# Reordering the prologue of a fused gated-attention and two-MLP kernel, and loading the range-check data in two rounds

### What is the reference?

```python
def _attn_ref(q, k, v, alpha):
    state = np.zeros((B, H, D, D))
    for t in range(S):
        state = alpha[:, :, t, :, None] * state + np.einsum('bhd,bhe->bhde', k[:, :, t], v[:, :, t])
        y[:, :, t] = np.einsum('bhd,bhde->bhe', q[:, :, t], state)

def _moe_ref(x, w_gate, w_val, w_out, rms_g):
    rms = np.sqrt(np.mean(x * x, axis=-1, keepdims=True) + 1e-06)
    xn = x / rms * rms_g
    g = xn @ w_gate
    silu = g * (1.0 / (1.0 + np.exp(-g)))
    return silu * (xn @ w_val) @ w_out

def _moe2_ref(x, domain_probs, w1, w2):
    p = domain_probs / (domain_probs.sum(-1, keepdims=True) + 1e-09)
    for e in range(E):
        out += p[:, e:e + 1] * (np.maximum(x @ w1[e], 0.0) @ w2[e])
```

### Which lines change?

In the prologue six keep-running products (`F 6`) go; the transposes of pair 3 stand ahead of `Y 1`; `YC` is gone and ScalarE copies y at `Y`; VectorE's read of the verdict (`ND 0`) comes before its copy of y (`YD 3`) and the square; and `CA 2`, `CA 3` move from behind the first value product to before `R 0`, so that four waits for them fall away. Behind the prologue the six later parts of alpha are loaded in two rounds of three into half of the room, the second round after three parts have been checked, and the checks stand at six places (11, 13, 14, 19, 20, 21), not two at each of 6, 12 and 18. The queue's wait for the second verdict comes before the loads of probabilities and of alpha, k and q of block 2, not after them.

```diff
--- before.py
+++ after.py
@@ -218,9 +218,9 @@
         acc = x2
         r_first = x2[:, NQ * KT * TQ - TQ:NQ * KT * TQ]
         assert spare_at[0] <= NQ * KT * TQ - TQ
-        LATER = APARTS - 2
-        part_range = x2[:, 0:LATER * AW].rearrange("p (n x) -> p n x", n=LATER)
-        assert LATER * AW <= NQ * KT * TQ - TQ
+        ROUND = 3
+        part_range = x2[:, 0:ROUND * AW].rearrange("p (n x) -> p n x", n=ROUND)
+        assert ROUND * AW <= NQ * KT * TQ - TQ and APARTS == 2 + 2 * ROUND
         prob_flat = prob[:, :, :].rearrange("p t e -> p (t e)")
         acc = x2
         r_first = x2[:, NQ * KT * TQ - TQ:NQ * KT * TQ]
@@ -423,14 +423,15 @@
 
 
         FIRST = [(name, int(f)) for name, f in
-                 (step.split() for step in ("F 10", "C 0", "T 0", "T 1", "TK 0", "F 6", "TQ 0", "TK 1", "TQ 1", "F 5",
-                                            "M 0", "M 1", "E 0", "S 0", "KS 0", "E 1", "C 1", "S 1", "KS 1", "T 2",
-                                            "KV 0", "ST 0", "KV 1", "YC 0", "T 3", "Y 0", "ST 1", "TK 2", "TQ 2",
-                                            "Y 1", "YC 1", "TK 3", "TQ 3", "M 2", "M 3", "S 2", "KS 2", "KV 2",
-                                            "ST 2", "S 3", "KS 3", "KV 3", "W 0", "Y 2", "YC 2", "ST 3",
-                                            "SQ 1", "SQ 2", "YD 3", "SQD 3", "ND 0", "N 0", "XS 0", "SS 0", "R 0"))]
+                 (step.split() for step in ("F 10", "C 0", "T 0", "T 1", "TK 0", "TQ 0", "TK 1", "TQ 1", "F 5", "M 0",
+                                            "M 1", "E 0", "S 0", "KS 0", "E 1", "C 1", "S 1", "KS 1", "T 2",
+                                            "KV 0", "ST 0", "KV 1", "T 3", "Y 0", "ST 1", "TK 2", "TQ 2",
+                                            "TK 3", "TQ 3", "Y 1", "M 2", "M 3", "S 2", "KS 2", "KV 2",
+                                            "ST 2", "S 3", "KS 3", "KV 3", "W 0", "Y 2", "ST 3",
+                                            "SQ 1", "SQ 2", "ND 0", "YD 3", "SQD 3", "N 0", "XS 0", "SS 0", "CA 2",
+                                            "CA 3", "R 0"))]
         assert NP == 4
-        RANGE_AT = (STEP, 2 * STEP, 3 * STEP)
+        RANGE_AT = (11, 13, 14, 19, 20, 21)
         FIRST_ORDER = [PAIR_ORDER[f] for f in range(1, NP)]
 
         def events():
@@ -441,8 +442,6 @@
             yield "G", 0, 0
             yield "C", 1, 0
             yield "V", 0, 0
-            yield "CA", 0, NP - 2
-            yield "CA", 0, NP - 1
             for i in range(NQ):
                 for f in range(FT):
                     last = f == FT - 1
@@ -461,8 +460,7 @@
                             for step, pair in AT.get(3 * f + sub, []):
                                 yield step, i + 1, pair
                         if i == 0 and 3 * f + sub in RANGE_AT:
-                            for c in range(2):
-                                yield "E", 0, 2 + 2 * RANGE_AT.index(3 * f + sub) + c
+                            yield "E", 0, 2 + RANGE_AT.index(3 * f + sub)
                         if 3 * f + sub == STEP * NP + 1 and i + 2 < NQ:
                             yield "C", i + 2, 0
                         if 3 * f + sub == 3 * (FT - 2) + 2 and i + 2 < NQ:
@@ -530,10 +528,12 @@
 
             def load_alphas(n):
 
-                c, home = CHECKED[n], part_range[:, n - 2, :]
+                c, home = CHECKED[n], part_range[:, (n - 2) % ROUND, :]
                 if n == 2:
                     sp.wait_ge(s_y, NP)
                     sp.wait_ge(s_st, NCH * NP)
+                elif n == 2 + ROUND:
+                    sp.wait_ge(s_exc, 2 + ROUND)
                 if c < 4:
                     hs = slice((c - 2) * H // 2, (c - 1) * H // 2)
                     src = alpha[0, hs, TQ:2 * TQ, :].rearrange("h (p t) d -> p h (t d)", p=P)
@@ -587,17 +587,16 @@
                 if n == NPIECE // 2 + 2:
                     fill_holes(1)
                 load_piece(n)
-                if 4 <= n < 7:
-                    load_alphas(2 * n - 6)
-                    load_alphas(2 * n - 5)
+                if n == 5 or n == 8:
+                    for c in range(ROUND):
+                        load_alphas((2 if n == 5 else 2 + ROUND) + c)
+            sp.wait_ge(s_wild, 2)
+            with sp.If(sp.value_load(wild[0:1, 2:3])):
+                serve_steps()
             sp.dma_start(prob[:, :, :], probs.rearrange("(t p) e -> p t e", p=P)).then_inc(s_prob, 16)
             for i in range(2, NQ):
                 next_a(i)
                 next_kq(i)
-                if i == 2:
-                    sp.wait_ge(s_wild, 2)
-                    with sp.If(sp.value_load(wild[0:1, 2:3])):
-                        serve_steps()
                 next_v(i)
                 fill_holes(i)
             def load_w1(pair):
@@ -839,7 +838,7 @@
         def _(act):
             def check_range(c):
 
-                part = half_range[:, c, :] if c < 2 else part_range[:, c - 2, :]
+                part = half_range[:, c, :] if c < 2 else part_range[:, (c - 2) % ROUND, :]
                 if c == 0:
                     act.wait_ge(s_const, CONST_BIAS)
                 if c < 2:
@@ -881,7 +880,7 @@
                     act.wait_ge(s_kt, u + 1)
                     wait_two(act, s_kv, i, f)
                     act.copy(k_sm, banks[2][:, 0:NCH * R].rearrange("p (c r) -> p c r", c=NCH)).then_inc(s_ks, 1)
-                elif name == ("Y" if i else "YC"):
+                elif name == "Y":
                     y_bank = own_of(i, f)[6]
                     act.wait_ge(s_y, u + 1)
                     n = PAIR_ORDER[f]
@@ -1129,8 +1128,6 @@
                     dve.tensor_scalar(held, part, MID - HALF, MID + HALF, ALU.max, ALU.min).then_inc(s_clamp, 1)
                 elif name == "T":
                     dve.wait_ge(s_ta, u + 1)
-                    if (i, f) == (1, 0):
-                        dve.wait_ge(s_st, NCH * NP)
                     dec, k_dm, q_dm, _, _, banks, _ = own_of(i, f)
                     for c in range(NCH):
                         at = slice(c * CH, (c + 1) * CH)
@@ -1517,9 +1514,7 @@
                             if i and f == 0:
                                 pe.wait_ge(s_rinv, i)
                             wait_two(pe, s_sm, i, f, 2)
-                        if which == 1 and (i, f) == (1, 0):
-                            pe.wait_ge(s_st, NCH * NP - 1)
-                        elif which == 1:
+                        if which == 1:
                             wait_two(pe, s_st, i, f, NCH)
                         if which == 2 and i:
                             pe.wait_ge(s_wild, 1)
@@ -1640,8 +1635,6 @@
                         last_out(i)
                         continue
                     wait_lower(pe, n)
-                    if n == 0:
-                        pe.wait_ge(s_st, NCH * NP)
                     if i == 0:
                         pe.wait_ge(s_wlo, piece_of(f, "out"))
                     for m in range(KT):
```

### Where does the old version spend its time?

One profiled execution on the slowest core, in us unless ns is written; L12 is line 12 of the kernel. 1 busy time (PEld: TensorE's weight loads), 2 busy tenths in 40 slices (PEclk: granted clock), 3 DMA queues, 4 the chain that ended last, 5 costly groups with the idle time before them and its releaser, 6 DMA issues.

```text
span 692.0 us, 10741 instructions
## 1 busy us (share of the span) xinstructions
PE 682.9 (99%) x3987; PEld 632.3 (91%) x3987; DVE 463.6 (67%) x820; ACT 266.1 (38%) x484; POOL 330.4 (48%) x417
## 2 busy tenths in 40 slices
PE   7999999999999999999999999999999999999998
PEld 7689999999999999998899999999999999999997
DVE  6876657555566543217978777877787778777876
ACT  4425533223522343226534433444344434443430
POOL 5479661111111215773394577457745774577200
PEclk9999999999999999999999999999999999999999
DMA  9997390008102001000011110111011101100003
GB/s 152 167 189 197 80 164 0 9 2 109 29 3 76 1 1 46 1 0 24 1 47 46 46 45 2 46 47 46 1 46 46 46 1 47 45 24 1 23 1 137
DMA packets 72230, 34.56 MB, mean 50 GB/s; under 512 B 53872, under 2 KB 71664, under 8 KB 72176
## 3 DMA queue, kind: packets, MB, share of 16 engines
q1 hardware_dynamic: 71728, 33.85, 22.1%
q10 hardware_dynamic: 448, 0.00, 0.0%
HBM read 30.89 MB, written 2.36 MB: 48 GB/s over the span
## 4 chain that ended last, share of the span: by engine, by line
PE 93%; DVE 3%; issue 1%; POOL 1%; SPq 1%; DVEq 0%
PE out_ps L1450 13%; PE out_ps L1451 13%; PE out_ps L1452 13%; PE hid_ps L1443 7%; PE hid_ps L1445 7%; PE hid_ps L1444 7%; PE at_ps L1697 5%; PE at_ps L1696 5%; PE at_ps L1695 4%; PE hid_ps L1696 2%; PE hid_ps L1697 2%; PE hid_ps L1695 2%; PE at_ps L1528 2%; PE at_ps L1542 2%; PE at_ps L1574 1%
## 5 line engine op out<-in xcount | busy, mean ns | idle before, releaser
L1326 DVE SCALAR_TENSOR_TENSOR x<-out_ps,prob,x 128x384 f32<-128x384 f32 x180 | 110.3, 613 | 57.7 <-PE out_ps L1452 57.7
L1451 PE MATMUL out_ps<-early_r,late_r 128*128 128x384 f32 x384 | 129.4, 337 | 0.0
L1452 PE MATMUL out_ps<-early_r,late_r 128*128 128x384 f32 x384 | 129.3, 337 | 0.0
L1450 PE MATMUL out_ps<-early_r,late_r 128*128 128x384 f32 x384 | 129.0, 336 | 0.0
L728 POOL TENSOR_TENSOR hid_lo<-act_sb,hid_hi 128x384 fp32r<-128x384 f32 x44 | 44.9, 1019 | 163.1 <-ACT hid_hi L950 163.1
L1000 ACT COPY late<-at_ps 128x512 f32<-128x512 f32 x105 | 61.8, 588 | 101.8 <-PE at_ps L1697 98.7
L1292 DVE TENSOR_TENSOR act_sb<-hid_ps,act_sb 128x384 f32<-128x384 f32 x48 | 26.6, 554 | 80.2 <-PE hid_ps L1445 80.2
L1450 PEld LDWEIGHTS out_ps<-early_r,late_r 128*128 128x128 f32 x384 | 72.1, 188 | 6.1 <-DVE x L1326 0.2
L1451 PEld LDWEIGHTS out_ps<-early_r,late_r 128*128 128x128 f32 x384 | 72.0, 188 | 5.6
L1452 PEld LDWEIGHTS out_ps<-early_r,late_r 128*128 128x128 f32 x384 | 72.1, 188 | 0.0
L950 ACT CAST hid_hi<-act_sb 128x384 fp32r<-128x384 f32 x48 | 24.6, 513 | 97.3 <-DVE act_sb L1292 97.3
(11 more groups left out here) (297 smaller groups left out, 1620.4 us busy)
## 6 DMA issues: line engine op xcount, KB each, us to landing
stage<-in_moe_w_dram SPq DMA_DIRECT2D x32, 384.0 KB, 3.7
stage<-in_moe_w_out_dram SPq DMA_DIRECT2D x4, 576.0 KB, 4.3
out_dram<-x SPq DMA_DIRECT2D x12, 192.0 KB, 1.9
stage<-in_moe_w_gate_dram SPq DMA_DIRECT2D x8, 216.0 KB, 4.2
stage<-in_moe_w_val_dram SPq DMA_DIRECT2D x8, 216.0 KB, 4.1
a_tm<-in_alpha_dram SPq DMA_DIRECT2D x9, 192.0 KB, 4.3
k_tm<-in_k_dram SPq DMA_DIRECT2D x9, 192.0 KB, 5.3
q_tm<-in_q_dram SPq DMA_DIRECT2D x9, 192.0 KB, 5.2
```

Source lines behind the costliest of these rows:

```text
L1326: dve.scalar_tensor_tensor(out=a, in0=part, scalar=p, in1=a, op0=ALU.mult, op1=ALU.add).then_inc(s_acc, 1)
L1450: pe.matmul(dst, ah, bh, start=first, stop=False)
L1451: pe.matmul(dst, ah, bl, start=False, stop=False)
L1452: return pe.matmul(dst, al, bh, start=False, stop=last)
```

### What were the times without the change?

| | before |
|---|---|
| time, median of 3 runs | 693.85 us (693.79 to 694.15) |
| the profiled execution's own time | 693.79 us |
| its span in the trace | 692.0 us |
| TensorE matmuls busy | 682.9 us (99% of the span) |
| VectorE busy | 463.6 us (67%) |
| ScalarE busy | 266.1 us (38%) |
| GpSimd busy | 330.4 us (48%) |
| the granted TensorE clock | full in all 40 slices |

### Faster or slower?

Change in run time: +0.7%.

The changed kernel takes 698.84 us (median of 4 runs, 698.36 to 699.27), beside 693.94 us of the kernel before on the same chip: a ratio of 1.007, 95% interval 1.0052 to 1.0088, or 4.9 us more. The profiled execution took 698.88 us, its span is 697.2 us. The forecast was 694.1 us.

What follows compares the result with a forecast made beforehand. TensorE was taken to bound all behind 45 us, VectorE the prologue's end. Updates 1.1 less read 0.4 make 0.7 us; TensorE's 0.42 us wait shrinks to 0.1, net +0.3 to +0.4: 694.1 us, range 693.4 to 695.2.

Steps and rivals of the forecast that it cites:

- starve something: Behind the first 45 us, TensorE busy in every slice: new order of alpha loads and checks gains nothing, can only starve.
- The rival by weights: Follow-up rival, behind the prologue: second round of alpha loads delays last weight pieces; new places alone 693.9 us; no chance given.
- The warm-up products: Prologue: the keep-running products that go were beside VectorE's own work; no cost given.
- The state updates: Prologue, pairs 2 and 3, between xn_lo and Newton steps: about 1.1 us, no idle time; net +0.3 to +0.4 us.
- the moved register read: Prologue, VectorE: 0.56 us read ahead of the copy of y leaves the chain; xn_lo starts about 0.4 us earlier.
- the prologue's share of the sum: First scaled gate and second gate product 0.7 us later, TensorE's 0.42 us wait shrinks to 0.1; net +0.3 to +0.4 us.
- The late loads: Block 2's alpha, loaded after second verdict, holds VectorE's clamp; without slack TensorE stalls 1.5 to 2 us, 696.0 us.
- an estimated slack of 0.6 us: Block 2: estimated room for alpha, which takes 4.3 us to land, before its late arrival stalls TensorE.
- The later copy of y for pair 0: Prologue: pushes the DMA queue back by some 1.5 us, which later weights seem to bear.

### Why was the prediction wrong?

**The main cause was not priced at all.** The changed kernel takes 4.9 us more, and 3.1 of them come from where ScalarE does the six later range checks. With the new places of the checks as the only change to the kernel before, it took 697.0 us, not 693.87; with the old places and loads of the checks put back, the changed kernel took 695.72 us, not 698.84. The step that failed: the prediction said that behind 45 us, where TensorE is busy in every slice, the new order of loads and checks can gain nothing and can only starve something, and then looked for starvation by data alone, by loads and weights. The engine time of a check stood at nothing in its sum. A check (a square and a relu with a sum) is 1.6 us of ScalarE, and two in a row are 3.1 us. In the kernel before they ran while ScalarE waited anyway for VectorE's scan and reciprocal. In the changed kernel two of them stand ahead of a silu whose input is ready: the silu starts at 93.00 us for an input that was there at 90.18. VectorE, which multiplies by that silu before it masks the scores, waits 3.4 us, ScalarE's copy of k comes last, and TensorE waits 0.89 us at 79.86 and 1.30 us at 95.99.

The page "Perfetto Trace Analysis" of the Trainium skill (Per-engine timelines, Tensor Engine Instruction) says that ScalarE, VectorE and GpSimd take their instructions strictly in order. By that rule a check that is early in the list delays every silu behind it, however ready; the trace agrees, with 2.8 us between the gate's arrival and the silu's start.

**A steadier spread is not a cheaper one.** Six places, not three, look gentler. But places 13 and 14 have no ScalarE work between them, nor 19 and 20, so that these stay pairs. They moved from a hole of some 4 us in ScalarE's work to a gap of 0.26 us between a cast and a silu. The one check whose new place is in a hole, at place 11, cost nothing: with the places alone changed, TensorE was 0.12 us behind the kernel before on one side of it and 0.13 us on the other.

**The rival by weights was not the cause of that step.** The second round of loads does hold the queue: the last gate piece was issued at 79.32, not 69.93 us, and was split at 87.64, not 79.91. TensorE waited 0.35 us once, at 92.86, for the lower half of a hidden tile, which GpSimd made only after that split. The new places without any second round cost the same 3.1 us.

**The warm-up products: the step failed.** Six products that only keep TensorE running were called harmless to lose, as they ran beside VectorE's own work. In the profiled execution without them TensorE had a hole of 1.15 us before the first transposes of q, and its granted clock was 0.50, the 1.2 GHz level, from 10 to 12 us, where it had been 1.00. Scores came late, and VectorE's scan of pair 2 began at 16.18, not 15.45 us. With the six products back in the changed kernel the clock was 1.00 in all four executions, and the median was 698.11 us, not 698.84: 0.7 us. The page "TensorE: Matmul & The Clock Gate" of the Trainium skill (What's actually happening) says that TensorE's clock is gated by how busy it has lately been. The runs agree in kind: the products were all that was put back, and the clock came back. Which hole brings it down they don't settle, as a hole of 1.11 us at the same place left it at 1.00 in the changed kernel with the old checks.

**The state updates: right in mechanism, and in size as far as it can be measured.** They were expected to find no idle time, to delay the second gate product by 1.1 us less the 0.4 us of the moved register read, and to cost 0.3 to 0.4 us at the end. Moved alone, in the kernel before, they took 1.04 us there and 0.8 to 0.9 us at the end (694.68 against 693.79 us; 694.5 to 694.7 at a full clock). The moved read gave 0.5 us back. With the six products back, the changed kernel was 0.58 us late at the second gate product (forecast 0.7) and 0.37 us late after it (forecast 0.3 to 0.4). With the old checks and the old place of the queue's wait put back as well, these were 0.32 and 0.09 us, and the median was 694.11 us. That this is the forecast 694.1 us confirms the prologue's share of the sum, within what eleven executions can tell (693.84 to 694.76 us).

**The late loads: seen, and held for too unlikely.** That block 2's alpha is loaded only after the second verdict was named as the strongest way to a loss, if an estimated slack of 0.6 us isn't there. It isn't: the loads of alpha start at 100.42, not 85.15 us, VectorE's clamp waits 3.07 us for them, and TensorE, 4.00 us behind the kernel before at the verdict, is 5.15 us behind at block 2's second pair. With the queue's wait for the verdict put back behind the loads, this growth of 1.15 us was 0.23 us. The size was forecast as 1.5 to 2 us. The prediction doesn't say from which rows its slack came. The trace shows the way: the silu behind the clamp starts at 108.08 us after 3.98 us without work, the norm of block 1 follows it, and TensorE then waits for a cast and for q.

**The later copy of y for pair 0** was expected to be borne by the later weights, and it was: it is still in the kernel that took 694.11 us, where TensorE never waits behind 50 us.

The parts add up: 3.1 us for the places, 0.7 for the products, 1.1 for the late loads, and 0.3 us (694.11 against 693.79 us, not clear of zero) for the rest of the prologue's new order, make 5.2 us for the 4.9 measured.

### What carries over to other kernels?

An engine that is 38% busy has room only in its holes. Before side work is moved, find in the timeline what ends the idle time ahead of its new place, and whether a result that others wait for stands behind it in the same list. Here work of 1.6 us was free where ScalarE waited for another engine's reciprocal, and free alone behind the copy of k; between a cast and a silu it was not. Products that compute nothing can keep the clock up through a wait for data: the clock fell in a smaller share of the executions with them than without. A queue's wait for a late verdict should stand behind the loads that don't depend on it (1.1 us here).

### What did the hardware show unexpectedly?

TensorE's clock fell after short holes: 1.15 us without work, before 8.67 us in the changed kernel, and 1.73 us, before 96.07 us in the changed kernel with the queue's wait for the verdict put back. At the lower level a product of 384 columns started every 0.32 us, not every 0.17 us. Holes of the same length also left it at 1.00: 1.31 us, before 14.87 us in the kernel before, and 1.70 us, before 95.23 us in the kernel with the new places of the checks alone. So the length of a hole doesn't decide it.

The same program does both. Of four executions of the changed kernel with the queue's wait put back, two took 697.2 and 697.3 us with a mean clock of 1.00, and two 699.3 and 699.6 us with 0.995. In the profiled one of the latter the clock fell twice, once in the prologue and once from 96 us. The second fall, behind a hole that cost 1.7 us by itself, cost some 1.3 us more (an estimate: TensorE fell 3.20 us behind over this stretch, where the changed kernel at a full clock there fell 1.94 us behind). In the kernel with only the state updates moved, the clock fell in the profiled execution although the six products were there. Over all executions whose clock was recorded, the mean was below 1.00 in 13 of 18 without them and in 17 of 63 with them; on the one chip known to have run both kinds, in 9 of 13 and 7 of 20. So they seem to make a fall rarer, and don't rule it out.
